# Second batch's expert steps: up weights loaded raw and split on chip, instead of kept ready in DRAM

## The diff under test

In the second batch's steps a quad's up weights come raw from `w_up` (the first three of them through the ring of two raw buffers, during the step before; all later ones through one buffer, `fast_raw`, in the place that the third `fast_w` buffer had). GpSimd sums them, and ScalarE and VectorE split them, at the places that `fast_split` and `fast_down` give. `up_kept` with its stores and loads is gone. The `fast_w` buffers now begin four parts earlier, and `odd_share` moves. SyncE's order in the second batch's steps changes with it. In ScalarE's and VectorE's `split_up` the bound is now `QUADS`, and the wait for the store is gone.

```diff
@@ -128,16 +128,16 @@
         G_END = G_AT + 7 * FT // 2 * PART
 
         (totals,), _ = place(0, ("totals", [7, 2, HALF], F32))
-        (odd_share,), _ = place(X_BYTES + 4 * PART, ("odd_share", [2, HALF], F32))
+        (odd_share,), _ = place(X_BYTES - 2 * PART, ("odd_share", [2, HALF], F32))
         share = [even_share, odd_share]
         (fast_h,), _ = place(HID_AT, ("fast_h", [4, FT // 2, HALF], F32R))
         (hid_g,), _ = place(G_AT, ("hid_g", [7, FT // 2, HALF], F32))
         (fast_l,), _ = place(G_AT, ("fast_l", [7, FT // 2, HALF], F32R))
-        FAST_AT = (X_BYTES + 8 * PART, X_BYTES + 8 * PART + 2 * FT // 2 * 4 * 2 * P, G_END)
+        FAST_AT = [X_BYTES + 4 * PART + n * FT * 2 * P * 4 for n in range(3)]
         fast_w = [place(at, (f"fast_w{n}", [FT // 2, 2, 2 * P], F32R))[0][0] for n, at in enumerate(FAST_AT)]
+        (fast_raw,), _ = place(G_END, ("fast_raw", UP, F32))
         (rows_out,), _ = place(EARLY_END - UP_BYTES, ("rows_out", [QB, DM], F32))
 
-        up_kept = nc.dram_tensor("up_kept", [E * FP, P, 2 * SLOTS * 2 * P], F32)
         down_kept = nc.dram_tensor("down_kept", [E, P, FT // 2, 2, 7 * 2 * P], F32)
         mix_kept = nc.dram_tensor("mix_kept", [NT * E, P], F32)
 
...
@@ -375,8 +370,11 @@
         def acc(c, t):
             return x_sb[:, 2 * (t // 3):2 * (t // 3) + 2, c * S + t % 3 * (DM // 2):c * S + (t % 3 + 1) * (DM // 2)]
 
+        def raw_up(quad):
+            return up_raw[:, quad % RAWS, :, :, :] if quad < RING_QUADS else fast_raw[:]
+
         def up_slot(quad, n):
-            return up_raw[:, quad % RAWS, n, :, :]
+            return raw_up(quad)[:, n, :, :]
 
         def x_quarter(c, k, half):
             return x_sb[:, 2 * k:2 * k + 2, c * S + half * HALF:c * S + (half + 1) * HALF]
...
@@ -458,11 +456,14 @@
                                          .rearrange("o t p c s -> (o t p) c s")).then_inc(q_in, 16)
 
                 def next_up(quad):
-                    sp.wait_ge(up_ready, len(PIECES) * (quad - RAWS + 1))
-                    if quad < FAST_QUAD:
+                    if quad < RING_QUADS:
+                        sp.wait_ge(up_ready, len(PIECES) * (quad - RAWS + 1))
                         load_up(quad)
-                    if quad - RAWS >= FIRST_KEPT:
-                        save_up(quad - RAWS)
+
+                def next_fast_up(quad):
+                    if quad < QUADS:
+                        sp.wait_ge(up_ready, len(PIECES) * quad)
+                        load_up(quad)
 
                 def next_down(tile):
                     if tile < FAST * FT:
...
@@ -484,29 +482,19 @@
                     sp.wait_ge(dsum_ready, FT // 2 * (s - GATE) + p + 1)
                     sp.dma_start(down_kept[s - GATE, :, p, :, 6 * P:14 * P], dsum_hl[:].rearrange("p c s d -> p c (s d)").bitcast(F32)).then_inc(dsum_saved, 16)
 
-                def load_fast_up(quad):
-                    if quad < QUADS:
-                        source = quad - FAST_QUAD + FIRST_KEPT
-                        sp.wait_ge(product, made[quad - UP_BUFS, "P4"])
-                        if quad - UP_BUFS < FAST_QUAD:
-                            sp.wait_ge(up_saved[quad % UP_BUFS], saved_up(quad - UP_BUFS))
-                        sp.wait_ge(up_saved[source % UP_BUFS], saved_up(source))
-                        sp.dma_start(up_hl[quad % UP_BUFS][:].rearrange("p c s k f -> p (c s k f)").bitcast(F32), up_kept[quad - FAST_QUAD]).then_inc(fast_up_in[quad % UP_BUFS], 16)
-
                 def load_fast_w(m):
                     e, k = divmod(m, 7)
                     if e < E:
                         if m < 3:
-                            sp.wait_ge(up_ready, len(PIECES) * FAST_QUAD)
+                            sp.wait_ge(xc_ready, SLOTS * len(turns))
+                            sp.wait_ge(up_ready, len(PIECES) * RING_QUADS)
                             sp.wait_ge(down_ready, FT * FAST)
                             sp.wait_ge(down_summed, 4 * PAIRS_KEPT)
-                            if m == 2:
-                                sp.wait_ge(dsum_ready, PAIRS_KEPT)
                         else:
                             sp.wait_ge(group_done, 2 * (m - 2))
                         for n in range(2):
                             sp.wait_ge(pair_saved[n], 32 * (2 * e + 2))
-                        sp.wait_ge(dsum_saved, 16 * (FT // 2 * e + 4) if m != 2 else 16 * PAIRS_KEPT)
+                        sp.wait_ge(dsum_saved, 16 * (FT // 2 * e + 4))
                         slot = RECIPE[ORDER[k]][0]
                         sp.dma_start(fast_w[m % 3][:].rearrange("p f c d -> p (f c) d").bitcast(F32), down_kept[e, :, :, :, slot * 2 * P:(slot + 1) * 2 * P]
                                      .rearrange("p f c d -> p (f c) d")).then_inc(fast_w_in[m % 3], 16)
...
@@ -546,12 +534,11 @@
                         next_up(quad + 5)
                     if s == FAST - 1:
                         save_sums(s, 1)
-                        load_fast_up(FAST_QUAD)
                         next_down(tile + 6)
+                        next_up(quad + 6)
                         next_down(tile + 7)
                         save_pair(s, 2)
                         save_sums(s, 2)
-                        load_fast_up(FAST_QUAD + 1)
                     else:
                         for j in range(3):
                             if s + 1 in turns:
...
@@ -574,7 +561,8 @@
                     if s == GATE + 3:
                         load_share(0)
                     if s == FAST - 1:
-                        load_fast_up(FAST_QUAD + 2)
+                        sp.wait_ge(dsum_saved, 16 * PAIRS_KEPT)
+                        next_fast_up(RING_QUADS)
                         for m in range(3):
                             load_fast_w(m)
                     if blk == NBLK - 1:
...
@@ -584,13 +572,16 @@
                                          acc(c, t)).then_inc(stored, 16)
                 for s in range(FAST, STEPS):
                     e, quad = s - FAST, s * FP
+                    if s > FAST:
+                        next_fast_up(quad + 3)
                     load_share(e + 1)
-                    for i in range(FP - 1):
-                        load_fast_up(quad + UP_BUFS + i)
+                    next_fast_up(quad + 4)
                     for k in range(7):
                         load_fast_w(7 * e + 3 + k)
-                        if k == 1:
-                            load_fast_up(quad + UP_BUFS + FP - 1)
+                        if k == 0:
+                            next_fast_up(quad + 5)
+                        elif k == 4:
+                            next_fast_up(quad + 6)
                 for t in range(QB // 2, QB):
                     sp.wait_ge(rows_ready[0], t - QB // 2 + 1)
                     sp.dma_start(out[(QB + t) * P:(QB + t + 1) * P, :], rows_out[:, t, :]).then_inc(stored, 16)
...
@@ -752,19 +744,25 @@
                     low_sums(s, 0)
                     sum_down(s, 1)
                     low_sums(s, 1)
-                    if s < FAST - 1:
-                        sum_up(quad + 5)
+                    sum_up(quad + 5)
                     sum_down(s, 2)
                     low_sums(s, 2)
+                    sum_up(quad + 6)
                     if s < FAST - 1:
-                        sum_up(quad + 6)
                         sum_up(quad + 7)
                     sum_down(s, 3)
                     low_sums(s, 3)
-                    if s < FAST - 2:
+                    if s < FAST - 1:
                         sum_up(quad + 8)
-                for n in range(QUADS - FAST_QUAD):
+                for s in range(FAST, STEPS):
+                    quad, n = s * FP, (s - FAST) * FP
                     mix_hidden(n)
+                    sum_up(quad + 3)
+                    for i in range(1, FP):
+                        mix_hidden(n + i)
+                    if s < STEPS - 1:
+                        for i in range(4, 7):
+                            sum_up(quad + i)
 
             @block.tensor
             def _(pe):
...
@@ -890,10 +888,7 @@
                 def multiply(quad, name, ps, add):
                     w, x = RECIPE[name]
                     s = quad // FP
-                    if s < FAST:
-                        pe.wait_ge(up_ready, len(PIECES) * quad + PIECE_OF[w] + 1)
-                    else:
-                        pe.wait_ge(fast_up_in[quad % UP_BUFS], 16 * ((quad - FAST_QUAD) // UP_BUFS + 1))
+                    pe.wait_ge(up_ready, len(PIECES) * quad + PIECE_OF[w] + 1)
                     if quad % FP == 0 and s in turns:
                         pe.wait_ge(xc_ready, SLOTS * turns.index(s) + x + 1)
                     n = 0
...
@@ -1352,21 +1345,33 @@
                     part = slice(0, FT // 2) if i is None else slice(i, i + 1)
                     nc.scalar.copy(fast_h[:, k % 4, part, :], hid_g[:, k, part, :]).then_inc(fast_h_ready, 1)
 
+                def fast_split(s, i, piece):
+                    if i == 0 and s > FAST:
```

(30 more changed lines are left out.)

## What the kernel has to compute

```python
# q, k, v: (2, 8, 768, 64); x: 1536 tokens x 512 after attention, 768 a batch
attn_out = _attn_ref(**attn_kwargs)                # windowed attention with global keys
x = attn_out.transpose(0, 2, 1, 3).reshape(B * S, H * D)
h = x @ w_in                                       # 512 -> 2048
x = (h * (1.0 / (1.0 + np.exp(-h)))) @ w_out       # 2048 -> 512
logits = x @ w_gate                                # 8 experts
P = np.exp(logits - logits.max())
for _ in range(8):
    P /= P.sum(1, keepdims=True) + 1e-09
    P /= P.sum(0, keepdims=True) + 1e-09
    P *= N / E
for e in range(E):                                 # every expert on every token
    h = np.maximum(x @ w1[e], 0.0)                 # 512 -> 1024
    out += P[:, e:e + 1] * (h @ w2[e])             # 1024 -> 512
```

## The kernel as it stood

| what | value |
|---|---|
| time of the profiled execution, us | 1372.64 |
| its span, us | 1370.8 |
| TensorE busy in the span | 1317.0 us, 96% |
| VectorE, ScalarE, GpSimd busy | 64%, 42%, 36% |
| DMA, HBM read and written | 189.16 MB and 120.64 MB |
| TensorE busy, 880 to 890 us and 890 to 900 us | 0.00 and 5.23 us |
| granted clock, 880 to 890 us and 890 to 900 us | 0.55 and 0.59 |
| GpSimd busy, 1020 to 1100 us | 27.32 us of 80 |
| VectorE busy, 1020 to 1100 us | 48.36 us of 80 |

### Profiler output for the unedited kernel

The page is one execution under the profiler, slowest core; times in us unless marked ns, Lnnn a source line. Parts: engine busy times, 40 slices in busy tenths (PEclk is TensorE's granted clock), DMA queues, the critical chain, the costliest instruction groups (busy, mean ns, idle before and its releaser), DMA issues.

```text
span 1370.8 us, 22616 instructions
## 1 busy us (share of the span) xinstructions
PE 1317.0 (96%) x8119; PEld 1246.1 (91%) x8119; DVE 879.6 (64%) x1506; ACT 578.5 (42%) x1155; POOL 497.1 (36%) x502
## 2 busy tenths in 40 slices
PE   9999999999999999989999999589999999999998
PEld 7899999999879898879989898589999999999998
DVE  8876687586787576656766576454655646464556
ACT  7974445263526353535445353232232414232232
POOL 6554030414273644444554522313241504233150
PEclk9999999999999999999999999889999999999999
DMA  9723121216496968777786967867777686778735
GB/s 330 237 80 108 47 77 47 79 46 242 173 328 234 367 259 333 286 278 274 302 318 262 355 238 246 290 241 252 261 224 248 205 273 234 267 265 238 265 105 170
DMA packets 138896, 311.31 MB, mean 227 GB/s; under 512 B 8000, under 2 KB 88224, under 8 KB 130592
## 3 DMA queue, kind: packets, MB, share of 16 engines
q1 hardware_dynamic: 138784, 309.82, 63.9%
HBM read 189.16 MB, written 120.64 MB: 226 GB/s over the span
## 4 chain that ended last, share of the span: by engine, by line
PE 77%; DMA 12%; DVE 4%; POOL 3%; SPq 2%; ACT 1%; issue 1%; ACTq 0%; POOLq 0%; DVEq 0%
PE bank L902 39%; PE bank L1011 13%; PE bank L971 10%; PE bank L968 10%; DMA fast_w<-down_kept 5%; DMA down_raw<-w_down 3%; DMA down_kept<-dsum_hl 2%; PE bank L818 2%; DVE up_hl L1710 2%; PE bank L801 2%; PE bank L785 1%; DMA up_hl<-up_kept 1%; DVE dsum_hl L1739 1%; SPq L511 1%; SPq L583 1%
## 5 line engine op out<-in xcount | busy, mean ns | idle before, releaser
L902 PE MATMUL bank<-xc_h,up_hl 128*128 128x384 f32 x2240 | 590.7, 337 | 30.1 <-DMA up_hl<-up_kept 18.5
L902 PEld LDWEIGHTS bank<-xc_h,up_hl 128*128 128x128 f32 x2240 | 408.5, 189 | 38.9 <-issue 20.2
L902 PE MATMUL bank<-xc_l,up_hl 128*128 128x384 f32 x1120 | 376.1, 336 | 0.0
L1011 PE MATMUL bank<-fast_h,fast_w 128*128 128x384 f32 x896 | 236.3, 339 | 8.1 <-DMA fast_w<-down_kept 8.1
L971 PE MATMUL bank<-down_hl,hid_h 128*128 128x512 f32 x768 | 238.0, 391 | 2.4 <-DVE down_hl L1715 2.3
L902 PEld LDWEIGHTS bank<-xc_l,up_hl 128*128 128x128 f32 x1120 | 211.5, 189 | 1.4
L1011 PEld LDWEIGHTS bank<-fast_h,fast_w 128*128 128x128 f32 x896 | 164.0, 189 | 10.4 <-DMA fast_w<-down_kept 10.4
L971 PEld LDWEIGHTS bank<-down_hl,hid_h 128*128 128x128 f32 x768 | 143.1, 188 | 31.6 <-DVE down_hl L1715 4.1
L1710 DVE TENSOR_TENSOR up_hl<-up_raw,up_hl 128x768 fp32r<-128x768 f32 x138 | 140.9, 1055 | 17.0 <-ACT up_hl L1231 15.1
L1011 PE MATMUL bank<-fast_l,fast_w 128*128 128x384 f32 x448 | 151.4, 338 | 0.0
L971 PE MATMUL bank<-down_hl,hid_l 128*128 128x512 f32 x384 | 149.9, 390 | 0.0
(11 more groups left out here) (160 smaller groups left out, 1777.4 us busy)
## 6 DMA issues: line engine op xcount, KB each, us to landing
up_kept<-up_hl SPq DMA_DIRECT2D x32, 1792.0 KB, 9.9
up_hl<-up_kept SPq DMA_DIRECT2D x32, 1792.0 KB, 8.7
fast_w<-down_kept SPq DMA_DIRECT2D x56, 1024.0 KB, 5.8
down_kept<-dsum_hl SPq DMA_DIRECT2D x32, 1024.0 KB, 6.1
up_raw<-w_up SPq DMA_DIRECT2D x48, 512.0 KB, 5.2
down_raw<-w_down SPq DMA_DIRECT2D x96, 256.0 KB, 3.2
down_kept<-down_hl SPq DMA_DIRECT2D x32, 512.0 KB, 5.6
v_sb<-vw SPq DMA_DIRECT2D x44, 256.0 KB, 4.5
```

The source lines that it names most:

```text
L902: mm = nc.tensor.matmul(ps[:, 0:HALF], a[quad % UP_BUFS][:, w, k, :], b[x][:, k, :], start=(n == 0 and not add), stop=(n == 5), skip_group ...
L1011: mm = nc.tensor.matmul(ps[:, 0:HALF], w[:, f, a, half * P:half * P + P], x[b], start=(f == 0 and a == b), stop=(f == FT // 2 - 1 and a == 1))
```

## Expected

TensorE was taken to bound the kernel in the second batch's expert steps; 26 + 14 - 15 - 8 gave +17 us, taken as +13 for overlapping waits: 1381 us, range 1356 to 1402.

## Measured

New time over old: 1.0298, so slower.

The changed kernel takes 1411.06 us (median of four runs, 1408.22 to 1416.25) against 1370.26 us for the kernel before on the same chip: a ratio of 1.0298 (95% interval 1.0256 to 1.034), about 41 us more, and above the stated range. The profiled execution's span is 1414.4 us against 1370.8 us, 43.6 us more.

What follows compares the result with a forecast made beforehand.

Steps and rivals of the forecast that it cites:

- The transition: Into the second batch's steps: the 18.2 us up-weight wait costs about 20 us with its slow clock; 15 go.
- The down weights: Second batch's steps: 8 us of waits go, but the fifth slot's load waits about 2 us in seven steps, 14 us.
- The fourth quad: Second batch's steps: GpSimd's sums start only when the load lands, so P5 waits some 3.3 us, 26 us in 8 steps.
- TensorE's busy time, and the clock: After the long wait at the transition the granted clock is 0.59 for a while, making that stall about 20 us.
- undiscounted sum of +17: Whole kernel: 26 + 14 - 15 - 8 = +17 us, before allowing for overlapping waits.
- the forecast of +13: Whole kernel: net slowdown of 13 us, giving 1381 us; slower by over 0.5% had chance 0.62.
- The discount: Whole kernel: some of the new waits will overlap, so +17 us is taken as +13.
- The other side: Early loads hide GpSimd's sums; 1.4 us a step left, down weights in time: 1356 us; faster by over 0.5%, 0.24.
- The last piece: Fourth quad's split late in VectorE's order: second piece ends at 959.2, P5 started at 957.78, 1.4 us lost.

Runs made afterwards that it cites:

- four moves: Against the changed kernel: third quad's split at once, fourth quad's second piece ahead of C22's addition, down weights' load earlier, second quad's T1 later; 1385.42 us.

## Afterwards

### Why the prediction was right in its direction and wrong in its size

The main cause: in each of the second batch's expert steps the added sums and splits stand at places in the engines' in-order lists, and the down weights' load at a place in SyncE's, where TensorE has to wait for them, and behind groups of such waits TensorE's granted clock falls to its lower level. It isn't the amount of added work. With all of it kept, five things were moved: the third quad's split is done at once, the fourth quad's second piece and its third stand earlier in VectorE's list, the parts of T1 (the slot of the hidden values that GpSimd mixes first) for the second quad stand later in ScalarE's and VectorE's, and SyncE issues the down weights' load ahead of a wait. So the kernel took 1353.59 us, 57 us less than the change as it was (1411.06 us) and 15 us less than the kernel before beside it (1368.2 us).

- **The transition.** The prediction gave back 15 of the 20 us that the 18.2 us wait for ready up weights cost. The 18.2 us wait is gone. The first step of the second batch, with new waits of its own, became 13.8 us shorter, and its start came 2.4 us later, so 11.4 us were gained. With the five places moved the gain was 18.9 us (P5 at its end at 915.89 us against 934.84). Right in kind; as a net gain of the changed kernel it was a little large.
- **The down weights.** The prediction took away 8 us of waits and put 14 us of new ones in for the fifth slot's load, which SyncE issues behind its wait for a split: 6 us net. The waits went from 8.1 to 12.6 us. The mechanism was right: with this load put ahead of the wait, the waits were gone and the kernel took 1399.47 us in place of 1411.06.
- **The fourth quad.** The prediction let P5 wait 3.3 us a step, 26 us in all, since GpSimd's sums for the fourth quad stand for a load and ahead of the mixing. The place and the engines were right, but it followed one path to one product. The trace shows three waits in a step, 1.48, 1.33 and 1.87 us, 4.7 us together: late mixing also holds ScalarE's next entry, with the copy of P5 behind it, and VectorE's, with the first piece behind it. This term was too small: 4.7 us a step for 3.3, and from 850 us on 35.9 us in all for 26.
- **TensorE's busy time, and the clock.** This is the step that failed: the prediction counted the clock once, at the long wait that goes away, and has no term for what the new waits do to the matmuls behind them. TensorE's idle time in the whole profiled execution rose by 22.7 us (53.8 to 76.5), not far from the undiscounted sum of +17. But its busy time rose too, by 20.9 us (1317.0 to 1337.9) with the same 8119 matmuls. In six steps it was 373.10 us in place of 356.45, 2.8 us a step, which over eight steps is an estimated 22 us of the 28 us by which the forecast of +13 misses the measured +41. Most of it is the clock, which was 0.51 behind the grouped waits: in the kernel where only the fourth quad's second piece was moved, the clock stayed at 1.00 and TensorE was busy for 362.40 us, 10.7 us less. The other 6 us stayed at the full clock, and no run singled out their cause.
- **The discount.** From +17 the prediction went down to +13 because waits would overlap. They didn't: TensorE's idle time rose by more than the undiscounted sum.
- **The other side.** It gave as the strongest way to a gain that the loads land so early that the sums hide, 1356 us. Making the load 4.7 us earlier took away the wait for P5's copy, but gave 1404.13 us, which can't be told from 1411.06. What reached 1353.59 us was the order in the lists of ScalarE, VectorE and SyncE, with GpSimd's left as it was. The cut of the fourth quad's work to one column, with load and waits kept, gave 1376.64 us, so it was the load together with the work behind it, and not the load's lateness alone, that held TensorE.
- **The last piece.** Which of the fourth quad's entries mattered most was not foreseen either: the prediction looked at the second piece (12 us when moved alone, 1399.18 us). The third piece, behind two low parts that nobody was waiting for, was worth 32 us once the others had been moved (1385.42 to 1353.59 us); what it is worth alone was not measured.

In stretches of 2 us away from a switch the granted clock was 0.50 or 1.00. The page TensorE: Matmul & The Clock Gate of the Trainium skill (section What's actually happening) gives the clock as binary, 1.2 GHz after idleness and 2.4 GHz otherwise. The trace agrees. In all, TensorE's longer busy time added half as much again to the waits: 16.7 us to 31.5 us in six steps.

The same split shows in the move of the third piece. Of the 23.1 us that it took off the six steps (389.18 to 366.10 us), 12.5 were idle time of TensorE (21.1 to 8.6 us) and 10.5 were busy time (368.04 to 357.55 us), while the mean clock went from 0.97 to 1.00.

Not settled is how near to each other, and how long, waits must be for the clock to fall; no run varied that alone.

### What to carry to other kernels

When work moves onto engines with room to spare, ask of each new entry what stands behind it in its engine's list and when TensorE needs that, and put the pieces that TensorE needs next ahead of those it needs later; the busy share tells nothing about this. A group of waits of one to two microseconds in a kernel bound by TensorE is to be priced with the longer busy time behind it, here half as much again. Test "too much work" against "wrong order" by keeping the work and moving it: a single move gained 12 us or nothing here, and all five together 57.

### What the hardware showed that was not expected

- Waits of 1.48, 1.33 and 1.87 us within 8.5 us, none of them long, were followed by a granted clock of 0.51. With the fourth quad's second piece moved ahead of VectorE's addition and scaling of C22 (the fourth quarter of the product) there were more waits, most of them shorter (36 in six steps, 37.2 us, against 30 and 42.5 us; none over 1.4 us for up slots, though P5's copy still kept TensorE waiting for up to 2.3 us); the clock stayed at 1.00, TensorE was busy for 362.40 us in place of 373.10, and the kernel took 1399.18 us in place of 1411.06.
- One of GpSimd's sums takes 0.74 us in the quads, but 2.25 us where VectorE works on the large low parts (timeline of the changed kernel, GpSimd, during the groups):

```profile
965.03 2.25 POOL L648 TENSOR_TENSOR fast_raw<-fast_raw 128x256 f32<-128x256 f32 x1
967.24 0.74 POOL L649 TENSOR_TENSOR fast_raw<-fast_raw 128x256 f32<-128x256 f32 x1
968.06 0.73 POOL L651 TENSOR_TENSOR fast_raw<-fast_raw 128x256 f32<-128x256 f32 x1
968.87 2.14 POOL L653 TENSOR_TENSOR fast_raw<-fast_raw 128x256 f32<-128x256 f32 x1
```

VectorE's low part of 1536 columns ran from 964.57 to 966.69 us, the next from 968.51 to 970.41, and each of the two long sums ends about 0.6 us behind one of them. The page SBUF — State Buffer of the Trainium skill (section SBUF: two separate sides) says that a VectorE operation with two inputs in SBUF and a GpSimd operation that reads SBUF exclude each other for the whole instruction; the trace agrees here. Where nobody waited for the sums this cost nothing: the kernel with five moves has the same 2.25 us sums and takes 1353.59 us. The same can fall on VectorE while TensorE waits for it: with four moves the fourth quad's third piece took 1.47 us (1012.19 to 1013.66) beside a GpSimd instruction that ran from 1011.81 to 1013.12, and TensorE waited 2.1 us for it. With five moves the same piece began at 1002.03 us, ahead of GpSimd's next instruction at 1002.18, and took 0.68 us.
